# Query tiles of a local attention with the head pair as innermost index

**Profiler page.** How to read it: one execution, slowest core, us unless ns; L and a number is a source line. 1 busy time by engine, 2 the same in 40 slices (tenths; PEclk the granted TensorE clock), 3 DMA queues, 4 the chain that set the end, 5 groups by cost and what they waited for, 6 DMA issues and landing times.

```text
span 448.2 us, 8017 instructions
## 1 busy us (share of the span) xinstructions
PE 432.2 (96%) x3292; PEld 368.7 (82%) x3292; DVE 185.6 (41%) x418; ACT 164.9 (37%) x358; POOL 68.5 (15%) x69
## 2 busy tenths in 40 slices
PE   0999999999899999999999999999999999999997
PEld 0788988889789988989888888888888888888885
DVE  6677468884576367542342442210111111111110
ACT  1586137774874248762222222231111113111112
POOL 4386300000001406101533330000000000000000
PEclk9999999999999999999999999999999999999999
DMA  8985027702346045000243210001000002000002
GB/s 250 254 222 152 3 70 228 197 2 62 76 123 225 2 120 163 2 3 1 74 138 133 79 47 2 0 29 66 0 1 0 0 1 94 1 0 0 1 0 94
DMA packets 25348, 32.68 MB, mean 73 GB/s; under 512 B 14720, under 2 KB 14736, under 8 KB 25312
## 3 DMA queue, kind: packets, MB, share of 16 engines
q1 hardware_dynamic: 24656, 29.57, 22.9%
q0 software_dynamic: 656, 2.60, 2.1%
HBM read 25.87 MB, written 3.15 MB: 65 GB/s over the span
## 4 chain that ended last, share of the span: by engine, by line
PE 89%; ACT 4%; DVE 3%; DMA 1%; SPq 1%; issue 0%; DVEq 0%; ACTq 0%
PE ps L950 21%; PE ps L951 21%; PE ps L949 21%; PE ps L1022 5%; PE ps L904 4%; PE ps L1003 4%; PE ps L931 3%; PE ps L988 2%; PE ps L917 2%; PE ps L943 2%; PE ps L990 2%; ACT probs L514 2%; DMA vT<-in_v_cols 1%; PE ps L1030 1%; SPq L310 1%; DVE neg_max L752 1%
## 5 line engine op out<-in xcount | busy, mean ns | idle before, releaser
L800 DVE SCALAR_TENSOR_TENSOR h_lo<-ps,h_hi 128x512 fp32r<-128x512 f32 x48 | 33.2, 692 | 142.3 <-ACT h_hi L553 141.5
L553 ACT ACTIVATE h_hi<-ps 128x512 fp32r<-128x512 f32 x48 | 28.7, 597 | 145.3 <-PE ps L951 145.0
L951 PE MATMUL ps<-h_hi,w2b_lo 128*128 128x512 f32 x156 | 61.4, 394 | 0.0
L950 PE MATMUL ps<-h_lo,w2b_hi 128*128 128x512 f32 x156 | 61.3, 393 | 0.0
L949 PE MATMUL ps<-h_hi,w2b_hi 128*128 128x512 f32 x156 | 60.7, 389 | 0.0
L950 PE MATMUL ps<-y_lo,wf_hi 128*128 128x512 f32 x96 | 38.1, 397 | 0.0
L949 PE MATMUL ps<-y_hi,wf_hi 128*128 128x512 f32 x96 | 38.0, 396 | 0.0
L904 PE MATMUL ps<-k_win,q_bd 128*128 128x120 f32 x192 | 27.9, 292 | 10.4 <-DVE k_win L648 10.4
L951 PE MATMUL ps<-y_hi,wf_lo 128*128 128x512 f32 x96 | 38.0, 395 | 0.0
L950 PEld LDWEIGHTS ps<-h_lo,w2b_hi 128*128 128x128 f32 x156 | 29.3, 188 | 7.2
L949 PEld LDWEIGHTS ps<-h_hi,w2b_hi 128*128 128x128 f32 x156 | 29.3, 188 | 7.0
(11 more groups left out here) (135 smaller groups left out, 852.1 us busy)
## 6 DMA issues: line engine op xcount, KB each, us to landing
v_win<-in_v_rows SPq DMA_DIRECT2D x24, 195.0 KB, 3.2
stage<-in_w_up SPq DMA_DIRECT2D x8, 512.0 KB, 3.9
w_stage<-in_w_down SPq DMA_DIRECT2D x16, 256.0 KB, 4.1
kT<-in_k_cols SPq DMA_DIRECT2D x8, 400.0 KB, 5.6
q_bd<-in_q_tiles SPq DMA_DIRECT2D x48, 64.0 KB, 4.0
vT<-in_v_cols SPq DMA_DIRECT2D x8, 384.0 KB, 5.5
q_b<-q_a SPq DMA_DIRECT2D x16, 192.0 KB, 3.2
out_t<-out_sb SPq DMA_DIRECT2D x11, 256.0 KB, 2.0
```

The costliest lines, as they stand in the source:

```text
L553: nc.scalar.activation(h_hi[:, n % 2, :], bank(4 + n % 2), ACT.Relu).then_inc(h_hi_made, 1)
L800: nc.vector.scalar_tensor_tensor(h_lo[:, n % 2, :], bank(4 + n % 2), 0.0, h_hi[:, n % 2, :], ALU.max, ALU.subtract).then_inc(h_ready, 1)
L950: mm(out, w_hi, x_lo, start=False, stop=False, skip_group_check=True)
L951: return mm(out, w_lo, x_hi, start=False, stop=stop, skip_group_check=True)
```

**Timings so far.**

- median of three runs: 450.16 us
- the profiled execution's own time: 449.95 us
- its span: 448.2 us
- PE busy: 432.2 us (96%)
- PEld (weight loads, under PE) busy: 368.7 us (82%)
- DVE, ACT, POOL busy: 185.6, 164.9, 68.5 us
- granted TensorE clock: 1.00 of full
- DMA packets, bytes: 25,348, of which 14,720 under 512 B; 32.68 MB
- query loads: issues, size, time to landing: 48, 64 KB each, 4.0 us
- score matmuls at line 904: 192 records, 292 ns mean

**Computes.**

```python
def _attn_ref(q, k, v):                       # [2, 8, 768, 64] each
    B, H, S, D = q.shape
    block, window = (32, 16)
    nb = S // block
    scale = 1.0 / np.sqrt(D)
    k_sum = k.reshape(B, H, nb, block, D).max(axis=3)
    v_sum = v.reshape(B, H, nb, block, D).mean(axis=3)
    scores_l = scale * np.matmul(q, k.transpose(0, 1, 3, 2))
    pos = np.arange(S)
    mask_l = np.abs(pos[:, None] - pos[None, :]) < window
    scores_s = scale * np.einsum('bhsd,bhnd->bhsn', q, k_sum)
    scores_s = scores_s + np.log(block)
    scores_l_m = np.where(mask_l, scores_l, -1000000000.0)
    scores_all = np.concatenate([scores_l_m, scores_s], axis=-1)
    ...                                       # softmax over scores_all
    v_all = np.concatenate([v, v_sum], axis=2)
    return np.matmul(a, v_all).astype(np.float32)
```

**Change tried.** The innermost two indices of the query tiles are exchanged, on the host, in DRAM and in SBUF. For a partition, a half tile of one DMA was four runs of 64 numbers (256 bytes each), and becomes one run of 256 numbers (1 KB). The stationary operand of a score matmul was 128 adjacent numbers, and becomes 128 numbers at a step of four (16 bytes). Bytes, instructions and order are the same.

```diff
-        q_bd = local.place("q_bd", [P, Q_RING, PAIRS, P], F32)
+        q_bd = local.place("q_bd", [P, Q_RING, P, PAIRS], F32)
...
                         for par in range(2):
                             h0 = D * par
-                            sp.dma_start(q_bd[h0:h0 + D, s, :, QT * par:QT * par + QT],
+                            sp.dma_start(q_bd[h0:h0 + D, s, QT * par:QT * par + QT, :],
                                          q_tiles[b, t, par]).then_inc(q_loaded[s], 16)
...
                 for p in range(PAIRS):
-                    mm(bank(t % 2, KEYS * p, KEYS * p + KEYS), q_bd[:, s, p, :], k_win[:, t % 2, p, :],
+                    mm(bank(t % 2, KEYS * p, KEYS * p + KEYS), q_bd[:, s, :, p], k_win[:, t % 2, p, :],
                        start=(p == 0), stop=False, skip_group_check=True)
...
-    a["q_tiles"] = q.reshape(B, PAIRS, 2, NT, QT, D).transpose(0, 3, 2, 5, 1, 4)
+    a["q_tiles"] = q.reshape(B, PAIRS, 2, NT, QT, D).transpose(0, 3, 2, 5, 4, 1)
```

**Forecast.** TensorE's unbroken row of matmuls was taken to bound the kernel from 20 us on. 450.2 - 2.3 (earlier start) + 0.3 (strided stationary load) = 448.2 us, range 446.8 to 456.5.

**Effect.** The kernel now needs 4.2% more time.

The kernel after takes 469.49 us (median of four runs, 468.56 to 470.05), against 450.33 us (449.54 to 451.03) for the kernel before in the same session. The ratio is 1.0416, 95% interval 1.0401 to 1.0431: 4.2% slower, 19.2 us.

What follows compares the result with a forecast made beforehand.

Steps and rivals of the forecast that it cites:

- Step 1: Whole kernel from 20 us: TensorE's unbroken row of matmuls bounds it, with query loads far ahead of their readers.
- Step 2: Start, 3 to 16 us: larger query packets speed the loads and move the start forward, saving 2.3 us, at most 3.1.
- Step 3: Score matmuls' stationary load at a 16-byte step: may grow 35 ns unharmed; costs less, 0.3 us in all.
- The other side: Score matmuls: strided load takes twice as long, 152 ns, and paces them; 7.9 us lost, about 455.8 us; slower: chance 0.30.

**Why the prediction was wrong.**

The main cause: with the stationary operand of the score matmuls, 128 float32 columns, at a step of 16 bytes, a score matmul of 120 moving columns takes 232 ns, where it took 111 ns with the columns adjacent. Its load hid behind the matmul before, and paces it now. With the old 256-byte packets and this step alone the kernel took 469.54 us; with the new packets and a unit step it took 450.56 us, against 469.49 for both changes and 450.3 to 450.8 for neither.

The size adds up. Eight score records of a tile went from 0.89 to 1.86 us, 0.97 us more, and the 20 tiles behind the first four make 19.4 us. The first four tiles together move the first value product by 0.5 us. Against that stand waits that the later TensorE no longer has. What TensorE waited for in the kernel before (us in total, times, longest):

```profile
PE ps L904 <- DVE k_win L648: 10.4, 1, 10.4
PE ps L988 <- ACT probs L514: 0.6, 2, 0.3
PE ps L931 <- ACT v_win L488: 0.8, 2, 0.6
PE ps L931 <- DVE y_lo L784: 0.5, 1, 0.5
PE ps L889 <- DVE v_sums L655: 0.4, 1, 0.4
```

and in the kernel after:

```profile
PE ps L904 <- DVE k_win L648: 10.1, 1, 10.1
PE ps L988 <- ACT probs L514: 0.6, 2, 0.3
PE ps L931 <- ACT v_win L488: 0.2, 1, 0.2
```

The wait for `y_lo` and one for `v_win` behind the first are gone, about 1.1 us. 19.4 + 0.5 - 1.1 is 18.8 us, and the spans differ by 18.6. The part of the start differs between executions, the rest does not: in the profile with the step alone the score matmuls began at 10.96 us, the first value product at 22.08, 2.0 us later than before, and 19.4 + 2.0 - 1.1 is 20.3 us where the spans differ by 20.1. Counted from the first score matmul, the first value product came after 9.6 us before, after 10.5 with both changes and after 11.1 with the step alone, so at the start the step costs 0.9 to 1.5 us.

**Step 1, TensorE bounds the kernel from 20 us on: right.** It is why none of the longer loads could hide elsewhere: every extra 0.97 us shows in the time, but for the 1.1 us of waits.

**Step 2, faster query packets bring the start forward by 2.3 us: wrong.** With the packets alone, at a unit step, the ratio was 1.0007 (0.9988 to 1.0026). Two readings failed. The first was the price of a packet: from 3 to 16 us I laid nearly the whole difference between 304 GB/s and the 400 of the quickest slices, 3.1 us, on the 256-byte packets. With 1,888 packets in place of 3,496 the same stretch ran at 303 GB/s. The packets of SyncE's queue kept the sixteen engines busy for 92.3% of it before and for 90.1% then, a difference of 0.3 us. Over the whole run they took 22.9% of sixteen engines' 448.2 us before and 21.4% of 448.7 us with the packets alone, which is 106 us for 9,216 packets less, 11.5 ns each. That is the highest value the profiles give: the two with the old packets come to 1,618 and 1,642 us of engine time, the five with the new ones to 1,536 to 1,571, so a packet is worth 5 to 11.5 ns. For the 1,608 saved in that stretch this is 1.2 us at most.

The second was the chain. It led back from the sums of the value columns to a load of 6.52 us, and I took its end for what released them. The timeline of VectorE in the kernel before tells more:

```profile
13.75 0.94 DVE L655 TENSOR_REDUCE v_sums<-vT 128x24 f32<-128x768 f32 x1
15.00 0.66 DVE L667 TENSOR_REDUCE neg_row_max<-ps 128x4 f32<-128x480 f32 x1 [0.31 <-PE ps L907]
15.58 0.35 DVE L662 TENSOR_SCALAR k_win<-kT 128x384 f32<-128x384 f32 x1
16.02 0.95 DVE L655 TENSOR_REDUCE v_sums<-vT 128x24 f32<-128x768 f32 x1
```

VectorE worked until 15.93 us on row maxima and key windows, which stand ahead in its program order and wait for the first score matmuls, and the load landed at 16.00. Had it landed 2.3 us earlier, the sum would have started 0.1 us earlier. All four sums together waited 0.6 us for loads. From the first score matmul on, the start is a round of TensorE and VectorE, not a transfer. What begins it is the landing of the keys, to which the chains of all the later profiles lead back, and the packets did not move that dependably: the first score matmul started at 10.44 and 10.96 us in the two profiles with the old packets, and between 9.67 and 11.10 in the five with the new ones.

**Step 3, the step costs less than 35 ns a load: wrong, and this made the loss.** The prediction held that a unit-step load fits in 76 ns under a matmul of 111, and so may grow by 35. The room was not the error: at a step of two, with twice as many pieces to read, a matmul took 117 ns, just over 111. The 76 ns themselves were carried over from loads of 64 columns, and no run confirms them. But the cost of the step stood on nothing that the trace showed, as the kernel before had no strided stationary operand. The other side as I put it, a column twice as dear, took 76 ns as the base and came to 152 ns and 455.8 us. Measured were 232 ns, 121 more than the matmul of before where the step was priced at 0.3 us in all, and 469.5 us. The range ended at 456.5, so it held only the mildest form of its own rival.

**What a load costs is shown by the other steps.** With steps of one, two, three, four and eight numbers, a score matmul took 111, 117, 174, 232 and 237 ns in the steady part. 128 columns lie in 32, 64, 96, 128 and 128 pieces of 16 bytes. At 1.81 ns a piece (232 / 128) the last four should be 116, 174, 232 and 232; at unit step the load is hidden. The 174 ns and 460 us for a step of three were written down before it ran. The kernels took 450.6, 451.1, 459.9, 469.5 and 470.5 us. The length of the stretch is not the measure, since twice as long a one, at a step of eight, added 2% to a score matmul.

The Trainium skill, page "SBUF — State Buffer", section "Specifications (TRN2)", says that SBUF has lines of 16 bytes and needs at least two hits on each for full bandwidth. In the time this nearly comes out: two float32 numbers a piece cost 6 ns a matmul, one cost 121 ns. Whether two a piece are read at full rate no run shows, because the load at a unit step stays hidden. The section "Door 1: The DMA port swizzle" of the same page goes on that one can stride for free as far as 4 numbers of float32. For the stationary operand the step of four was the one that took 469.5 us, so here the measurement decides: it is not free.

**Why the first tiles hardly suffered.** There TensorE worked at about half its later pace in the kernels before and after (the matmul of the band mask, line 907, took 0.61 us instead of 0.37, at a granted clock that reads 1.00). From the first start of a tile's scores to the start of the band matmul behind them, eight matmuls took 1.83 and 1.70 us at unit step in the first two tiles, 0.23 and 0.21 us each, and 1.99 and 1.81 us at a step of four, 0.25 and 0.23 us each. So the strided load did not take twice its steady 232 ns there. This fits a load whose pace is set by reading the 16-byte pieces and not by TensorE's own; a run that separates the two was not made.

**Left open:** the true cost of a load at unit step, which no run uncovers (it is hidden, at or below 111 ns); why a step of eight is 5 ns dearer than one of four, or whether this is due to the other tile that it reads; and whether it is pieces that count or the step itself, up to 16 bytes. At the steps that were run the two give the same numbers, and no pattern with uneven gaps was run.

**What to carry to other kernels.**

Before a layout is turned for the sake of DMA packets, look at who reads the tile, and how often: here 48 loads off the critical path got easier, and 192 stationary loads on the busiest engine got dearer. Keep at least two float32 columns of a stationary operand in each 16 bytes (that cost 6 ns a matmul here), or price the load at 1.8 ns for each piece touched and compare it with the time of the matmul that it has to hide behind. And when a chain of waits ends in a transfer, look at the reader's own timeline: if it was busy until the transfer landed, a faster transfer brings only the difference.

**What the runs showed of the hardware that was not expected.**

- Where the load of 128 float32 stationary columns sets the pace, a matmul takes 1.8 ns for each 16-byte piece touched: 117, 174, 232 and 237 ns for 64, 96, 128 and 128 pieces, at steps of 8, 12, 16 and 32 bytes.
- While TensorE ran at about half its later pace, this load was hardly slower: 0.25 and 0.23 us a matmul at a step of 16 bytes, against 0.232 in the steady part.
- Four times fewer, four times larger packets for the queries (256 bytes to 1 KB) left the rate of a stretch with nearly full DMA engines as it was, 304 and 303 GB/s; over the whole run a packet less was worth 5 to 11.5 ns of one DMA engine.
